# The second layer's second product with g held in the array and the weights moving

## The diff under test

In the second layer alone, the second product swaps its operands: a chunk of 128 tokens of g (64 partitions, one half of the array) is loaded, and the rows of `wout` move. The columns of `wout` are reordered for that layer, hi first (192), then lo (192): the `hi` part of g is multiplied with all 384 columns, the `lo` part with the first 192. The four chunks of tokens are the four banks of `py`. Each bank gets both halves of the array one after the other: the halves work on chunks (0, 1), then (2, 3), then crossed (1, 0) and (3, 2). Two steps are done as one block, which waits for g of both. The result has tokens on the partitions, so that the sums go straight to one store per tile.

```diff
-            def out_of_hidden(layer, j, n, before=None, first_use=False):
+            def out_of_hidden_1(j, n, before=None, first_use=False):      # as before, for layer 1
...
+            def out_of_hidden_2(t, j, n, before=None, first_use=False):
...
+                pe.wait_ge(g_lo_ready, n + 2)
+                w, parts = wout[1], 6 * (steps // 2 * t + j // 2)
+                for i, (c_0, c_1) in enumerate(((0, 1), (2, 3), (1, 0), (3, 2))):
+                    opens = j == 0 and i < 2
+                    if before is not None and i < 2:
+                        pe.wait_ge(out_summed, 2 * before - 1 + i)
+                    elif i == 1:
+                        pe.wait_ge(g_used, 2 * n)
+                    else:
+                        pe.wait_ge(out_part, parts + (0, 0, 2, 4)[i])
+                    for f in range(PER_STEP * j, PER_STEP * (j + 2)):
+                        s, at = f // PER_STEP % G_BUFS, f % PER_STEP * TILE
+                        toks_0 = slice(at + c_0 * P, at + (c_0 + 1) * P)
+                        toks_1 = slice(at + c_1 * P, at + (c_1 + 1) * P)
+                        start, stop = opens and f == 0, i >= 2 and f == blocks - 1
+                        nc.tensor.matmul(py[:, c_0, 0:2 * channels], g_hi[low, s, toks_0], w[low, f, :],
+                                         start=start, stop=False)
+                        nc.tensor.matmul(py[:, c_1, 0:2 * channels], g_hi[high, s, toks_1], w[high, f, :],
+                                         start=start, stop=False)
+                        mm_0 = nc.tensor.matmul(py[:, c_0, 0:channels], g_lo[low, s, toks_0], w[low, f, 0:channels],
+                                                start=False, stop=stop)
+                        mm_1 = nc.tensor.matmul(py[:, c_1, 0:channels], g_lo[high, s, toks_1],
+                                                w[high, f, 0:channels], start=False, stop=stop)
+                    if i < 3:
+                        mm_0.then_inc(out_part, 1)
+                        mm_1.then_inc(out_part, 1)
+                mm_0.then_inc(g_used, 2)
+                mm_1.then_inc(g_used, 2)
...
             def copy_res(t):
-                copy_out(end_2(t), step_2(t) + steps, res)
-
-            def swap_res(t):
-                sc.wait_ge(out_summed, 2 * end_2(t))
-                copy(res_swap[:], res[high, 1], res_swapped)
+                sc.wait_ge(out_part, 6 * (steps // 2) * (t + 1))
+                copy(res_low[:, 0:2, :], py[:, 0:2, channels:2 * channels], out_copied)
+                sc.wait_ge(g_used, 2 * (step_2(t) + steps))
+                copy(res_low[:, 2:4, :], py[:, 2:4, channels:2 * channels], out_copied)
...
             def sum_res(t):
-                ve.wait_ge(res_swapped, t + 1)
-                nc.vector.tensor_tensor(res[low, 1], res[low, 1], res_swap[:], ALU.add).then_inc(res_ready, 1)
-
-            def turn_y(t, part):
...
-                nc.vector.transpose(y_squares[rows, part], res[rows, part]).then_inc(y_turned, 1)
+                if not (isinstance(t, int) and t == 0):
+                    ve.wait_ge(y_stored, t * DMA)
+                for c in (0, 2):
+                    ve.wait_ge(out_copied, 2 * end_2(t) - 1 + c // 2)
+                    nc.vector.tensor_tensor(y_out[:, c:c + 2, :], py[:, c:c + 2, 0:channels], res_low[:, c:c + 2, :],
+                                            ALU.add).then_inc(out_summed, 1)
...
             def store_y(t):
-                for k in range(channels // SQUARE):
...
+                sp.wait_ge(out_summed, 2 * end_2(t))
+                rows = out[bass.ds(t * TILE, TILE), :].rearrange("(c p) d -> p c d", p=P)
+                sp.dma_start(rows, y_out).then_inc(y_stored, DMA)
```

More of the change, by code:

```diff
@@ L106, in conv_ffn_ffn @@
         wout = [sb(f"wout{n}", [P, blocks, 2 * channels], F32R) for n in (1, 2)]
-        out_columns = [slice(0, P), slice(P, 2 * P), slice(2 * P, 2 * P + REST), slice(2 * P + REST, 2 * channels)]
+        out_columns = [[slice(0, P), slice(P, 2 * P), slice(2 * P, 2 * P + REST), slice(2 * P + REST, 2 * channels)],
+                       [slice(0, P), slice(channels, channels + P), slice(P, channels),
+                        slice(channels + P, 2 * channels)]]
+        main_low, main_high, rest_low, rest_high = 0, 1, 2, 3
         raw_in = sb("raw_in", [P, 2, 2, q_cols])
@@ L134, in conv_ffn_ffn @@
         mid = sb("mid", [P, 2, TILE])
-        res, y_squares = raw_in[:, 0], raw_in[:, 1]
-        swaps = raw_out.rearrange("p a c d -> p (a c d)")
-        mid_swap, res_swap = swaps[:, 0:TILE], swaps[0:REST, TILE:2 * TILE]
+        mid_swap = raw_in[:, 0, 0]
+        res_low, y_out = raw_out[:, 0], raw_out[:, 1]
         ph = ctx.enter_context(nc.psum_tensor("ph", [P, 2, PER_STEP, TILE], F32))
@@ L170, in conv_ffn_ffn @@
         mid_split = sem("mid_split")
-        res_swapped = sem("res_swapped")
-        res_ready = sem("res_ready")
-        y_turned = sem("y_turned")
+        out_part = sem("out_part")
         y_stored = sem("y_stored")
@@ L183, in conv_ffn_ffn @@
         N_COPIED, N_CONV, N_X = 4, 2 * (taps - 1), 2 * (P // SQUARE) * DMA
-        N_Y = channels // SQUARE * DMA
         low, high = slice(0, REST), slice(REST, P)
@@ L242, in _ @@
                 store_y(t)
-            sp.wait_ge(y_stored, N_Y * tiles)
+            sp.wait_ge(y_stored, DMA * tiles)
         @block.gpsimd
@@ L268, in _ @@
                 wi, wo = win[layer], wout[layer]
-                hi_main, lo_main, hi_rest, lo_rest = out_columns
+                hi_main, lo_main, hi_rest, lo_rest = out_columns[layer]
                 if n < 2:
@@ L327, in into_hidden_b @@
                 mm_0.then_inc(h_ready, 1)
-            def out_of_hidden(layer, j, n, before=None, first_use=False):
+            def out_of_hidden_1(j, n, before=None, first_use=False):
                 if first_use and j % q_steps == 0:
-                    q = quarters - 1 if layer and j == 4 else j // q_steps
-                    pe.wait_ge(weights_ready, 3 * (layer * quarters + q + 1))
+                    pe.wait_ge(weights_ready, 3 * (j // q_steps + 1))
                 pe.wait_ge(g_lo_ready, n + 1)
-                w, s = wout[layer], j % G_BUFS
+                w, s = wout[0], j % G_BUFS
                 first, final = j == 0, j == steps - 1
@@ L342, in out_of_hidden @@
                     f, toks = PER_STEP * j + b, slice(b * TILE, (b + 1) * TILE)
-                    mm_0 = nc.tensor.matmul(py[:, 0], w[low, f, col:col + P], g_part[low, s, toks],
+                    mm_0 = nc.tensor.matmul(py[:, main_low], w[low, f, col:col + P], g_part[low, s, toks],
                                             start=first and i == 0, stop=final and i == 5)
-                    mm_1 = nc.tensor.matmul(py[:, 1], w[high, f, col:col + P], g_part[high, s, toks],
+                    mm_1 = nc.tensor.matmul(py[:, main_high], w[high, f, col:col + P], g_part[high, s, toks],
                                             start=first and i == 0, stop=final and i == 5)
@@ L353, in out_of_hidden @@
                     f, toks = PER_STEP * j + b, slice(b * TILE, (b + 1) * TILE)
-                    mm_0 = nc.tensor.matmul(py[:, 2], w[low, f, 2 * P:2 * channels], g_part[low, s, toks],
+                    mm_0 = nc.tensor.matmul(py[:, rest_low], w[low, f, 2 * P:2 * channels], g_part[low, s, toks],
                                             start=first and i == 0, stop=final and i == 3)
-                    mm_1 = nc.tensor.matmul(py[:, 3], w[high, f, 2 * P:2 * channels], g_part[high, s, toks],
+                    mm_1 = nc.tensor.matmul(py[:, rest_high], w[high, f, 2 * P:2 * channels], g_part[high, s, toks],
                                             start=first and i == 0, stop=final and i == 3)
@@ L359, in out_of_hidden @@
                 mm_1.then_inc(g_used, 1)
+            def out_of_hidden_2(t, j, n, before=None, first_use=False):
+                if first_use and j <= 4:
+                    q = quarters - 1 if j == 4 else j // q_steps
+                    pe.wait_ge(weights_ready, 3 * (quarters + q + 1))
+                pe.wait_ge(g_lo_ready, n + 2)
[26 more added lines that the diff above has]
+                mm_1.then_inc(g_used, 2)
@@ L361, in round_of, with out_of_two @@
+            def out_of_two(layer, t, j, n, before=None, first_use=False):
+                if layer:
+                    out_of_hidden_2(t, j, n, before, first_use)
+                else:
+                    for i in range(2):
+                        out_of_hidden_1(j + i, n + i, before if i == 0 else None, first_use)
             def round_of(t, base):
@@ L371, in round_of @@
                         into_hidden_b(layer, k % steps, base + k)
[L372 to L381, removed]
+                    n = base + two - LAG
+                    if two < LAG and peeled and t == 1:
+                        out_of_two(0, 0, steps - LAG + two, n, first_use=True)
+                    elif two < LAG:
```

(45 more changed lines are left out.)

## The computation

```python
x = attn_out.reshape(B * S, D)             # 16384 x 192, after the causal filter
h = x @ w_in;    g = h - np.tanh(h);  x = g @ w_out        # first layer
h = np.maximum(x @ w_in2, 0.0);       y = h * h @ w_out2   # second layer
```

## Baseline

| | |
|---|---|
| median of 3 runs | 2326.25 us (2326.09 to 2330.57) |
| the profiled execution's own time | 2327.25 us |
| its span in the trace | 2325.4 us |
| mean granted TensorE clock | 0.997 of full speed |
| TensorE matmuls, busy | 2279.8 us (98%), 19460 matmuls |
| TensorE weight loads, busy | 1838.0 us (79%), 19460 loads |
| VectorE, busy | 1760.8 us (76%) |
| ScalarE, busy | 1320.3 us (57%) |
| out of `wout`, second product (lines 343, 345): one matmul, mean | 0.393 us |
| one weight load of the same lines, mean | 0.185 us |
| one turn and store group: store `out_y`, 64 KB, x192 | 1.8 us to landing |

### Profiler output for the unedited kernel

One profiled execution on the slowest core, in us unless ns is written; L12 is line 12 of the kernel. 1 busy time (PEld: TensorE's weight loads), 2 busy tenths in 40 slices (PEclk: granted clock), 3 DMA queues, 4 the chain that ended last, 5 costly groups with the idle time before them and its releaser, 6 DMA issues.

```text
span 2325.4 us, 48316 instructions
## 1 busy us (share of the span) xinstructions
PE 2279.8 (98%) x19460; PEld 1838.0 (79%) x19460; DVE 1760.8 (76%) x1862; ACT 1320.3 (57%) x1608; POOL 63.3 (3%) x55
## 2 busy tenths in 40 slices
PE   3999999999999999999999999999999999999998
PEld 3788888888888888888888888888888888888887
DVE  7777877777877778777778777787777777777865
ACT  3555555555655555555555556555555556565554
POOL 8200000000000000000000000000000000000000
PEclk9999999999999999999999999999999999999999
DMA  6100000000000000000000000000000000000000
GB/s 141 23 8 11 16 16 16 16 0 16 16 16 16 9 7 16 16 16 16 0 16 16 16 16 11 4 16 16 16 16 0 16 16 16 16 14 2 7 8 15
DMA packets 243242, 37.10 MB, mean 16 GB/s; under 512 B 237072, under 2 KB 241168, under 8 KB 243216
## 3 DMA queue, kind: packets, MB, share of 16 engines
q1 hardware_dynamic: 241104, 36.47, 8.9%
q10 hardware_dynamic: 2112, 0.26, 0.1%
HBM read 24.12 MB, written 12.58 MB: 16 GB/s over the span
## 4 chain that ended last, share of the span: by engine, by line
PE 97%; DVE 2%; ACT 0%; issue 0%; DMA 0%; SPq 0%; DVEq 0%
PE py L343 30%; PE ph L309 25%; PE ph L322 20%; PE py L354 20%; DVE conv L648 1%; PE py L345 1%; PE ph L311 0%; PE py L356 0%; DVE g_lo L612 0%; DVE g L603 0%; PE ph L324 0%; DMA x_squares<-in_x 0%; DVE a_rest L624 0%; ACT act L430 0%; DVE x_turn L636 0%
## 5 line engine op out<-in xcount | busy, mean ns | idle before, releaser
L430 ACT ACTIVATE act<-ph 128x1024 f32<-128x1024 f32 x512 | 521.0, 1018 | 639.5 <-PE ph L324 639.5
L612 DVE TENSOR_TENSOR g_lo<-g,g_hi 128x1024 fp32r<-128x1024 f32 x512 | 630.9, 1232 | 77.8 <-ACT g_hi L424 72.2
L343 PE MATMUL py<-g_hi,wout 64*128 64x512 f32 x2048 | 559.5, 393 | 0.4 <-DVE g_lo L612 0.4
L345 PE MATMUL py<-g_hi,wout 64*128 64x512 f32 x2048 | 559.5, 393 | 0.0
L605 DVE SCALAR_TENSOR_TENSOR g<-ph,act 128x1024 f32<-128x1024 f32 x256 | 312.7, 1221 | 233.4 <-ACT act L430 233.4
L343 PEld LDWEIGHTS py<-g_hi,wout 64*128 64x128 f32 x2048 | 379.1, 185 | 92.8 <-DVE g_lo L612 0.8
L603 DVE TENSOR_TENSOR g<-ph,act 128x1024 f32<-128x1024 f32 x256 | 312.4, 1220 | 182.1 <-ACT act L430 182.1
L424 ACT ACTIVATE g_hi<-g 128x1024 fp32r<-128x1024 f32 x256 | 271.3, 1060 | 281.0 <-DVE g L603 279.0
L345 PEld LDWEIGHTS py<-g_hi,wout 64*128 64x128 f32 x2048 | 379.1, 185 | 0.3
L309 PE MATMUL ph<-a_hi,win 64*128 64x512 f32 x1024 | 323.0, 395 | 33.1 <-DVE a_rest L624 23.1
L311 PE MATMUL ph<-a_hi,win 64*128 64x512 f32 x1024 | 323.0, 395 | 0.0
(11 more groups left out here) (78 smaller groups left out, 5366.4 us busy)
## 6 DMA issues: line engine op xcount, KB each, us to landing
x_squares<-in_x SPq DMA_DIRECT2D x252, 64.0 KB, 2.3
out_y<-raw_in SPq DMA_DIRECT2D x192, 64.0 KB, 1.8
raw_out<-in_moe_w_out SPq DMA_DIRECT2D x8, 384.0 KB, 4.7
raw_in<-in_moe_w_in SPq DMA_DIRECT2D x8, 256.0 KB, 3.5
raw_in<-in_moe_w_in SPq DMA_DIRECT2D x16, 128.0 KB, 4.0
x_squares<-in_x ACTq DMA_DIRECT2D x4, 64.0 KB, 2.8
taps_raw<-in_weight SPq DMA_DIRECT2D x1, 0.2 KB
```

What stands on the lines that cost most here:

```text
L343: mm_0 = nc.tensor.matmul(py[:, 0], w[low, f, col:col + P], g_part[low, s, toks], start=first and i == 0, stop=final and i == 5)
L345: mm_1 = nc.tensor.matmul(py[:, 1], w[high, f, col:col + P], g_part[high, s, toks], start=first and i == 0, stop=final and i == 5)
L430: nc.scalar.activation(act[:, j % 2], src, ACT.Relu if layer else ACT.Tanh).then_inc(act_ready, 1)
L612: nc.vector.tensor_tensor(g_lo[:, j % G_BUFS], g[:, j % 2], g_hi[:, j % G_BUFS].bitcast(F32), ALU.subtract).then_inc(g_lo_ready, 1)
```

## Forecast, written ahead of the run

The prediction took TensorE to bound the kernel, with 97% of the chain that ended last. 9.6 us saved in the second product's blocks plus 2 us at the end made about 12 us: 2314 us, range 2294 to 2358.

## Timing with the edit

Change in run time: -0.67%.

The kernel after takes 2311.24 us (median of 6 runs, 2310.54 to 2313.23) where the kernel before takes 2326.66 us (median of 6, 2326.09 to 2330.57). The ratio is 0.9933, 95% interval 0.992 to 0.9945: 15.4 us less. The span of the profiled execution went from 2325.4 to 2308.7 us.

The account below looks back on a forecast made before the run.

Parts of the forecast that it names:

- the short pair is held by the load, 0.107 us: Second layer's second product: a 192-column pair streams 0.080 us but waits for the next weight load, 0.107 us.
- a 384 pair takes 0.160 + 0.020 us: Same product: a 384-column pair takes 0.160 us of streaming plus 0.020 us, 0.180 us, hiding its successor's load.
- the sum had 0.287 us: Forecast time of one 384 pair plus one 192 pair; sixteen make 4.59 us a block against 4.67 before.
- forecast as 9.6 us: Saving in the second product's blocks: 0.075 us each, four blocks in each of 32 tiles.
- The two rivals: Two other prices for the second product's weight loads, giving about 2300 us or 2355 us; slower by over 0.2% had chance 0.39.
- no load is exposed and each costs 0.02 us: Second product: every load hides behind a matmul; 4.48 us a block, about 2300 us; no separate chance given.
- the short pair pays 0.02 us on top of the load: Second product: 0.127 + 0.180 us sixteen times, 4.91 us a block, 2355 us; chance of slower by over 0.2%: 0.39.
- VectorE, ScalarE and the stores are off the path until the end: Around the change these have slack, so their savings (no turning of y, one store per tile) count only at the end.
- the predicted 2 us: At the kernel's end, leaving out the second sum, swap and turns was estimated to take 2 us off.

## Looking back

### Why the prediction was right

**Main cause.** In a block of two steps the second layer's second product ran 20 pairs of matmuls of 512 columns (a pair is one matmul in each half of the array's rows, side by side), one pair every 0.233 us, 4.67 us in all. Now it runs 16 pairs of 384 columns at 0.176 us and 16 of 192 at 0.108 us, 4.54 us in all, for 9,216 columns moved through the array where it moved 10,240. TensorE alone sets the pace, so a block gives 0.11 us, net of a late matmul behind it, and 128 blocks give 14 of the 15.4 us; the rest is at the end. The saving would be larger if the loads, 32 pairs for 20, were all hidden. Those behind the 192-column matmuls are not: that pair takes 0.108 us where its columns need 192 / 2.4 = 0.080.

**That the short pair is held by the load, 0.107 us: right.** The forecast was that a pair of 192 columns lasts as long as the load of the weights behind it, and no longer; I had taken the 0.107 us from a restart after a stall in the kernel before. With the short matmuls cut from 192 to 96 columns the kernel took 2314.6 us, 3.4 us more and not 82 us less. With the loads behind three in four of them half as wide besides, it took 2267.87 us. The loads themselves show it in the kernel after (timeline of weight loads, start us, length us):

```profile
1201.96 0.18 PEld L376 LDWEIGHTS py<-wout,g_hi 64*128 64x128 f32 x1
...
1202.06 0.19 PEld L380 LDWEIGHTS py<-wout,g_lo 64*128 64x128 f32 x1
...
1202.24 0.18 PEld L376 LDWEIGHTS py<-wout,g_hi 64*128 64x128 f32 x1
...
1202.35 0.19 PEld L380 LDWEIGHTS py<-wout,g_lo 64*128 64x128 f32 x1
```

The load for the next 192 pair starts at 1202.06, 0.02 us after the recorded start of the 384 pair (1202.04), and 0.10 us after the load before it (1201.96): the 384 pair really began only when its weights had been loaded. The load behind a 384 pair comes 0.18 us later (1202.24), when that pair has streamed. Over all blocks of the trace the medians of these two steps are 0.108 us, for a short pair, and 0.176 us, for a 384 pair, 0.284 us together. Where the load behind the short pair has 64 columns, the 0.108 us become 0.055. The Trainium skill, "TensorE: Matmul & The Clock Gate", section "LDWEIGHTS (loading the stationary operand)", states a load of P columns as P / 1.2 ns, with P the columns and not the rows. By it 128 columns would take 107 ns and 64 columns 53 ns, an estimate from the page; the traces agree, with 0.108 and 0.055 us.

**That a 384 pair takes 0.160 + 0.020 us: a little too much.** The 0.020 us was read off 512-column matmuls as a fixed price of a hidden load. It is not fixed: the 384 pair took 0.176 us, 0.016 over its columns at 2.4 GHz, and 0.173 us where every matmul of the product had 384 columns (2436.92 us). For a pair of 384 and one of 192 together the sum had 0.287 us for 0.284 measured, 6 us in 2,048. Two smaller things were not in the sum and go opposite ways: the first 384 pair of a block finds its weights loaded, about 2 us in all, and the matmul behind each block is 0.026 us late, about 3 us. So the saving in the blocks was forecast as 9.6 us and is 14, and the forecast of 2314 us was 3 us too high. That these errors partly cancel is luck; that they are all small is not, since the two prices they start from were read from rows.

**The two rivals.** That no load is exposed and each costs 0.02 us would have given 2300 us; the kernel with the short matmuls cut to 96 columns rules it out, since by it those columns would have been worth 82 us. That the short pair pays 0.02 us on top of the load, 0.127 us in all, would have given 2355 us; the short pair took 0.108.

**That VectorE, ScalarE and the stores are off the path until the end: right, as far as tried.** With a sum and two turns a tile put back on VectorE, 53.7 us of busy time of the 66.7 us that it had lost, the kernel took 2312.59 us with the same span of 2308.7 us. ScalarE's swap and the smaller stores were not tried; that they are off the path rests on the chain that ended last, in which ScalarE and DMA have 0%. At the end, the predicted 2 us came as 2.7 us less after the start of ScalarE's last copy and 0.6 us of new wait, in which the last block waits for g of its second step. The prediction called the copy at 2318.59 us ScalarE's first; it is the second and last, as this row of the kernel before shows, but nothing of the 2 us hangs on that:

```profile
2317.66 0.60 ACT L424 ACTIVATE raw_in<-py 128x512 f32<-128x512 f32 x1 [5.20 <-PE py L345]
```

**How much room is left.** One row of VectorE and one of TensorE in the kernel after:

```profile
1205.85 1.22 DVE L630 SCALAR_TENSOR_TENSOR g<-ph,act 128x1024 f32<-128x1024 f32 x1
```

```profile
1207.50 0.39 PE L304 MATMUL ph<-a_hi,win 64*128 64x512 f32 x1
```

This g is done at 1207.07, and the matmul that waits for it, the first of the next step, starts at 1207.50. The spare time there is 0.43 us of a block's 8.76. When 96 columns and half-wide loads made the blocks 0.62 us shorter, just this wait opened and took back two fifths, 32 of 80 us.

### What to carry to other kernels

Price a swap of the operands by pairs, not by columns alone: a matmul costs the longer of its own stream and of the load of the weights behind it. Here 128 columns of weights in float32r took 0.108 us, so that a matmul under some 260 columns (0.108 x 2400, an estimate; 192 and 96 columns were tried, and cost the same) is paid as if it had them; give the side with more columns to the moving operand, and put a short stream next to a narrow load. Before counting on a shorter TensorE block, read how long before its use the other engines' result is ready; a saving larger than that comes back as a wait.

### What was not expected of the hardware

What a matmul takes beyond columns / 2.4 is no fixed price. At a granted clock of 1.00 (2.4 GHz) a pair of 512 columns took 0.2333 us, 0.020 over its columns. A pair of 384 took 0.173 us between pairs of 384, 0.176 between pairs of 192 and 0.179 between pairs of 96 (read from the starts of the loads): 0.013, 0.016 and 0.019 over the same columns. Early in the trace before, where the granted clock was 0.50 (1.2 GHz, 41.2 to 43.6 us), matmuls of 512 columns started 0.42 to 0.43 us apart, which is 512 / 1.2 with nothing on top. What takes the extra time at the higher clock, and whether it belongs to the load or to the columns, stays open; no run here separates it.

An exposed load takes time in proportion to its width: 0.055 us for 64 columns and 0.108 us for 128, which leaves next to no fixed part.
